# Clearing all attention operands on VectorE, and reordering the prologue of an attention and two-MoE kernel

### What is the reference?

```python
scores = scale * np.matmul(q, k.transpose(0, 1, 3, 2))      # (4, 8, 576, 576), head_dim 64
log_f = np.log(np.clip(f, 0.0001, 1.0))
cum = np.cumsum(log_f, axis=-1)
decay = cum[:, :, :, None] - cum[:, :, None, :]
scores = np.where(causal, -1000000000.0, scores + decay)
scores = scores - np.max(scores, axis=-1, keepdims=True)
attn = np.exp(scores)
attn = attn / (np.sum(attn, axis=-1, keepdims=True) + 1e-09)
x = np.matmul(attn, v)          # then to (2304, 512)
# MoE 1: cosine routing (expert_emb, tau), the best of 8 experts, gate * relu(x @ w1[e]) @ w2[e]
# MoE 2: routing by x @ w_gate, the best of 8 experts, gate * relu(x @ w1[e]) @ w2[e]
```

### Which lines change?

VectorE clears the operand rows of all three buffers (and the other constant tiles) before it clamps the gates; GpSimd clears none. ScalarE's dummy Exp stands directly behind the logarithm and reads ones_row, ahead of the first Q copy. VectorE's remainder of Q 0 is placed ahead of the scan, and the remainders of Q 1 and K 1 ahead of the minima of head 0. SyncE issues the loads of Q and K of head 1 ahead of V of head 0, and tau, the gate weights and V of head 1 ahead of the wait for the cumulative sum. The single semaphore s_dve, for which the first warm-up also waits, is now raised after the last clear.

```diff
@@ -301,17 +301,16 @@
                 sp.dma_start(x1[b * S + FT * P:(b + 1) * S, cols], o_rows[b % 2][0:LR, FT, cols]).then_inc(x1_stored, 16)
 
             load_qk(0)
+            load_qk(1)
             load_v(0)
-            load_qk(1)
             sp.dma_start(emb_s[:].rearrange("d h e -> d (h e)"), emb_t).then_inc(s_ins, 16)
+            sp.dma_start(tau_s[:], tau).then_inc(s_ins, 16)
+            sp.dma_start(wg_s[:], wg.rearrange("(c p) e -> p c e", p=P)).then_inc(s_ins, 16)
+            load_v(1)
             sp.wait_ge(s_dve, 1)
             sp.wait_ge(s_cum, 1)
             load_c(0)
-            sp.wait_ge(s_pool, 2)
             load_c(1)
-            sp.dma_start(tau_s[:], tau).then_inc(s_ins, 16)
-            sp.dma_start(wg_s[:], wg.rearrange("(c p) e -> p c e", p=P)).then_inc(s_ins, 16)
-            load_v(1)
 
             for h in range(HEADS):
                 if h + 2 < HEADS:
@@ -322,17 +321,14 @@
                     load_qk(h + 2)
                     if h > 0:
                         sp.wait_ge(t_done[QT - 1], h)
-                    else:
-                        sp.wait_ge(s_pool, 3)
                     load_c(h + 2)
                     if h > 0:
                         sp.wait_ge(pv_done, h)
                     load_v(h + 2)
                 if h == 0:
-                    sp.wait_ge(s_const, 1)
                     sp.dma_start(x1[TOK:TOK + 1, :], zrow[:]).then_inc(s_init, 16)
                     sp.dma_start(y1[TOK:TOK + 1, :], zrow[:]).then_inc(s_init, 16)
-                    sp.wait_ge(s_pool, 4)
+                    sp.wait_ge(s_pool, 2)
                     for m in range(2):
                         sp.dma_start(tab[m].rearrange("(p r) c -> p r c", p=P), tinit[:]).then_inc(s_init, 16)
                 if h >= HEADS - 2 * H and (h - HEADS) % 2 == 0:
@@ -608,6 +604,7 @@
         def _(act):
             act.wait_ge(s_ln, 1)
             act.activation(logf, logf, ACT.Ln).then_inc(s_ln, 1)
+            act.activation(sq_j[0:HEADS, 0, 0:1], ones_row[:, 0:1], ACT.Exp)
 
             def leading_q(h):
 
@@ -654,8 +651,6 @@
                 act.copy(whi[b][:, c, :], stage[:, c, :]).then_inc(w_hi[c], 1)
 
             leading_q(0)
-            act.wait_ge(s_ln, 2)
-            act.activation(sq_j[0:HEADS, 0, 0:1], logf[:, 0:1], ACT.Exp)
             leading_q(1)
             row_in(0)
 
@@ -761,13 +756,23 @@
                         linked[0] += 1
                 dve.wait_ge(dch, chain[0].get() if chain else linked[0])
 
-            link(dve.memset(qB[0][D:P, :].bitcast(F32), 0.0), dve.memset(kB[0][D:P, :].bitcast(F32), 0.0))
-            dve.memset(qB[0][CUM:CUM + 2, :].bitcast(F32), 1.0)
-            dve.memset(kB[0][ROW:ROW + 1, :].bitcast(F32), -1.0)
-            dve.memset(kA[0][:, S:SP_].bitcast(F32), 0.0)
-            dve.memset(kB[0][0:D, S:SP_].bitcast(F32), 0.0).then_inc(s_dve, 1)
-
-            link(dve.memset(ones_row, 1.0))
+            def operand_rows(a):
+
+                link(dve.memset(qB[a][D:P, :].bitcast(F32), 0.0), dve.memset(kB[a][D:P, :].bitcast(F32), 0.0),
+                     dve.memset(kA[a][:, S:SP_].bitcast(F32), 0.0), dve.memset(kB[a][0:D, S:SP_].bitcast(F32), 0.0))
+                dve.memset(qB[a][CUM:CUM + 2, :].bitcast(F32), 1.0)
+                return dve.memset(kB[a][ROW:ROW + 1, :].bitcast(F32), -1.0)
+
+            dve.memset(half[:], 0.5)
+            dve.memset(zrow[:], 0.0)
+            dve.memset(ones_row, 1.0)
+            operand_rows(0)
+            dve.memset(smin[:].bitcast(F32), 0.0)
+            dve.memset(o_t[:, S:SP_], 0.0)
+            dve.memset(probT[:, PT_AT[QT - 1]:], 0.0)
+            operand_rows(1)
+            operand_rows(2).then_inc(s_dve, 1)
+
             dve.wait_ge(s_f, 16)
             link(dve.tensor_scalar(logf, logf, 0.0001, 1.0, ALU.max, ALU.min))
             dve.sem_inc(s_ln, 1)
@@ -793,22 +798,18 @@
                                   ALU.subtract).then_inc(k_lo, 1)
 
             leading_k(0)
+            rest_q(0)
             dve.wait_ge(s_ln, 2)
             link(dve.tensor_tensor_scan(cum, ones_row, logf, 0.0, ALU.mult, ALU.add))
             link(dve.tensor_copy(cum_hl[:, 0, :], cum))
             dve.tensor_tensor(cum_hl[:, 1, :], cum, cum_hl[:, 0, :].bitcast(F32), ALU.subtract).then_inc(s_cum, 1)
-            rest_q(0)
             rest_k(0)
             leading_k(1)
+            rest_q(1)
+            rest_k(1)
             dve.wait_ge(s_pool, 1)
-            dve.memset(smin[:].bitcast(F32), 0.0)
-            dve.memset(o_t[:, S:SP_], 0.0)
-            dve.memset(probT[:, PT_AT[QT - 1]:], 0.0)
-            dve.memset(half[:], 0.5)
-            dve.memset(zrow[:], 0.0)
             dve.tensor_copy(iota8[:], iota_i[:])
-            link(dve.tensor_copy(identr[:], ident[:]))
-            dve.sem_inc(s_const, 1)
+            dve.tensor_copy(identr[:], ident[:]).then_inc(s_const, 1)
 
             def mins(h, j):
 
@@ -841,13 +842,8 @@
                                        emb_n[0:D, 3, :].unsqueeze(1).to_broadcast([D, H, E]), ALU.mult))
                 dve.sem_inc(s_embn, 1)
 
-            mins(0, 4)
-            rest_q(1)
-            mins(0, 3)
-            mins(0, 2)
-            mins(0, 1)
-            mins(0, 0)
-            rest_k(1)
+            for j in reversed(range(QT)):
+                mins(0, j)
             embeddings()
 
             def norm(h):
@@ -1122,19 +1118,7 @@
                 pool.wait_ge(k_hi, h + 1)
                 pool.tensor_copy(kB[a][0:D, 0:S], kA[a][0:D, 0:S].bitcast(F32)).then_inc(k_cp, 1)
 
-            def operand_rows(a):
-
-                plink(pool.memset(qB[a][D:P, :].bitcast(F32), 0.0))
-                plink(pool.memset(kB[a][D:P, :].bitcast(F32), 0.0))
-                plink(pool.memset(kA[a][:, S:SP_].bitcast(F32), 0.0))
-                plink(pool.memset(kB[a][0:D, S:SP_].bitcast(F32), 0.0))
-                plink(pool.memset(qB[a][CUM:CUM + 2, :].bitcast(F32), 1.0))
-                plink(pool.memset(kB[a][ROW:ROW + 1, :].bitcast(F32), -1.0))
-                pool.sem_inc(s_pool, 1)
-
-            operand_rows(1)
             copies(0)
-            operand_rows(2)
             copies(1)
             pool.iota(tok_i[:], pattern=[[S, B], [P, QT]], base=0, channel_multiplier=1)
             pool.affine_select(out=trib[:], in_=trib[:], compare_op=ALU.is_gt, fill=0.0, base=0,
```

### What does the profiler show before the change?

How to read it: one execution, slowest core, us unless ns; L and a number is a source line. 1 busy time by engine, 2 the same in 40 slices (tenths; PEclk the granted TensorE clock), 3 DMA queues, 4 the chain that set the end, 5 groups by cost and what they waited for, 6 DMA issues and landing times.

```text
span 968.3 us, 16409 instructions
## 1 busy us (share of the span) xinstructions
PE 905.5 (94%) x5244; PEld 725.4 (75%) x5245; DVE 549.9 (57%) x1512; ACT 403.2 (42%) x708; POOL 233.6 (24%) x299
## 2 busy tenths in 40 slices
PE   6999999999989669999999999985999999999996
PEld 6677677666666558888888888874888888888885
DVE  6655657647556507847667776741666243526633
ACT  2444444454543305534525552521555252525532
POOL 6111122212210342323232323222222112222211
PEclk7999999999988869999999999996999999999998
DMA  5242342443521047616245554521666124616110
GB/s 145 68 120 71 113 119 80 148 130 97 163 85 55 26 144 264 207 42 213 92 141 171 185 169 141 170 71 27 206 208 217 45 96 158 207 39 207 45 34 22
DMA packets 59242, 119.64 MB, mean 124 GB/s; under 512 B 11934, under 2 KB 20638, under 8 KB 59204
## 3 DMA queue, kind: packets, MB, share of 16 engines
q1 hardware_dynamic: 49476, 96.90, 31.2%
q0 software_dynamic: 9440, 22.18, 7.0%
q10 hardware_dynamic: 288, 0.07, 0.0%
HBM read 104.14 MB, written 17.99 MB: 126 GB/s over the span
## 4 chain that ended last, share of the span: by engine, by line
PE 87%; ACT 4%; DVE 3%; DMA 3%; issue 2%; POOL 1%; SPq 0%; POOLq 0%; DVEq 0%; ACTq 0%
PE ps L587 26%; PE ps L558 26%; PE ps L415 7%; PE ps L428 7%; PE ps L423 4%; PE ps L378 3%; PE ps L381 3%; PE ps L395 3%; PE ps L396 2%; PE ps L433 2%; ACT qB L629 2%; PE ps L383 1%; PE ps L405 1%; PE ps L399 1%; ACT o_rows L637 1%
## 5 line engine op out<-in xcount | busy, mean ns | idle before, releaser
L975 DVE TENSOR_TENSOR wlo<-stage,whi 128x1024 fp32r<-128x1024 f32 x136 | 160.0, 1221 | 36.9 <-ACT whi L654 35.2
L654 ACT CAST whi<-stage 128x1024 fp32r<-128x1024 f32 x136 | 133.7, 1056 | 0.1
L720 ACT ACTIVATE h_s<-ps 128x512 f32<-128x512 f32 x44 | 26.3, 598 | 224.6 <-PE ps L558 224.6
L623 ACT ACTIVATE probT<-ps 128x576 f32<-128x576 f32 (+4 forms) x160 | 66.2, 434 | 125.1 <-PE ps L399 114.7
L415 PE MATMUL ps<-probT,v_s 128*65 128x448 f32 (+4 forms) x384 | 111.8, 402 | 0.0
L558 PE MATMUL ps<-whi,xT_hi 128*128 128x512 f32 x352 | 96.8, 398 | 3.0 <-DVE xT_lo L1029 3.0
L587 PE MATMUL ps<-whi,hT_hi 128*128 128x512 f32 x352 | 99.4, 404 | 0.0
L587 PE MATMUL ps<-whi,hT_lo 128*128 128x512 f32 x352 | 99.2, 403 | 0.0
L558 PE MATMUL ps<-wlo,xT_hi 128*128 128x512 f32 x352 | 96.6, 397 | 0.0
L558 PE MATMUL ps<-whi,xT_lo 128*128 128x512 f32 x352 | 96.5, 397 | 0.0
L395 PE MATMUL ps<-qB,kB 97*128 97x288 f32 (+2 forms) x192 | 87.7, 461 | 7.9 <-ACT qB L629 7.7
(11 more groups left out here) (181 smaller groups left out, 1562.8 us busy)
## 6 DMA issues: line engine op xcount, KB each, us to landing
stage<-in_moe_w SPq DMA_DIRECT2D x128, 512.0 KB, 4.5
q_raw<-in_q SPq DMA_DIRECT2D x64, 144.0 KB, 3.2
k_raw<-in_k SPq DMA_DIRECT2D x64, 144.0 KB, 3.1
v_s<-in_v SPq DMA_DIRECT2D x32, 162.5 KB, 2.3
x<-o_rows SPq DMA_DIRECT2D x8, 512.0 KB, 3.0
kB<-cum_hl SPq DMA_DIRECT2D x64, 2.2 KB, 1.7
table<-entry POOLq DMA_INDIRECT x44, 2.2
table<-tinit SPq DMA_DIRECT2D x2, 288.0 KB
```

The costliest lines, as they stand in the source:

```text
L623: act.activation(probT[0:M, PT_AT[t]:PT_AT[t] + S - t * P], ps[0:M, T_AT[t]:T_AT[t] + S - t * P], ACT.Exp, scale=-1.0).then_inc(exps_done, 1)
L654: act.copy(whi[b][:, c, :], stage[:, c, :]).then_inc(w_hi[c], 1)
L975: dve.tensor_tensor(wlo[b][:, c, :], stage[:, c, :], whi[b][:, c, :].bitcast(F32), ALU.subtract).then_inc(w_lo[c], 1)
```

### How long did it take before?

| what | us |
|---|---|
| median of 3 runs (lowest, highest) | 969.89 (968.5, 972.29) |
| profiled execution, its own time | 969.89 |
| its span | 968.3 |
| PE, DVE, ACT, POOL busy | 905.5, 549.9, 403.2, 233.6 |
| first DVE clear starts | 1.15 |
| clamp of the gates starts | 4.71 |
| both parts of the cumulative sum are written | 10.05 |
| first by-query matmul of head 0 | 12.64 |
| first by-key matmul of head 0 | 21.64 |

### What did the forecast say?

The prediction took one prologue chain, from the clamp to the first by-key matmul, to set the end: 7.9 us later at the first score matmul, less 1.0 given back, +6.9, less 0.4, +6.5; 976.2 us, range 973.4 to 978.8.

### Faster or slower?

Slower: a run takes 1.0% more time than it did.

The changed kernel takes 1.0101 times the time of the kernel before (95% interval 1.0077 to 1.0127), which is 9.8 us of 969.9. More runs of the changed kernel are on record: with them it has 27, with a median of 979.50 us (973.31 to 985.58). So the loss in the whole time is known to about 2.5 us only. The profiled execution of the changed kernel took 977.94 us.

The account below looks back on a forecast made before the run.

Parts of the forecast that it names:

- the chain that ends the prologue: Prologue: clamp, logarithm, scan, high and low parts, transfer into kB, first score matmul (12.64 us), first by-key matmul (21.64 us).
- the clears ahead of the clamp: VectorE, prologue: two more operand sets 5.6 us, zero row and small clears about 0.8; clamp starts near 11.1, 6.4 later.
- a prologue d us later ends the kernel d us later: From the first by-key matmul heads follow on TensorE in fixed rhythm, so prologue delay d becomes about d at the end.
- the scan and the two parts of the sum: Prologue, after the remainder of Q 0: scan 1.34 us and two parts 1.3, giving the cumulative sum at 18.0 against 10.05.
- what the moved remainders give back: Around the minima: remainder of K 1 no longer behind them, 0.75 us; Q 1 no longer between, 0.2; together 1.0.
- the zero row with the small clears: VectorE ahead of the clamp: these clears add about 0.8 us.
- casts without contention: Last term of the sum: some 0.4 us less for casts that run without contention, from +6.9 to +6.5.
- the clamp's 0.45 us instead of 0.90: VectorE, prologue: the clamp takes about 0.5 us without GpSimd's contention, 0.90 before.
- The part between the end of the logarithm and the scan: ScalarE and VectorE, prologue: Exp table and dummy 1.5 us, Q copy 0.7, remainder of Q 0 0.9.
- the transfer: From cumulative sum to first score matmul: 2.5 us, putting that matmul at about 20.5 us, 7.9 later.
- The strongest counter-case: VectorE clears faster with GpSimd quiet, TensorE keeps its high clock: returns 3 to 4 us, 972.5; no separate chance.

### Why the kernel became slower, and by more than the forecast

**The main cause.** The clears of operand sets 1 and 2 were put on VectorE ahead of the clamp of the gates, the first link of the chain that ends the prologue. On GpSimd they had run beside it. They take 6.08 us and account for 5.09 of the 9.41 us by which the prologue grew. With those clears alone put back on GpSimd the first by-key matmul of head 0 (the start of the regular part of the kernel) came at 25.96 us instead of 31.05, and the ratio to the kernel before fell from 1.0101 (1.0077 to 1.0127) to 1.0052 (1.0028 to 1.0076); before the change it was at 21.64 us. With the clears left on VectorE but placed behind the clamp it came at 25.26 us and the ratio was 1.0038 (1.0008 to 1.0069), so the place is at fault, not the engine's total work; of the two sets one ran there while VectorE would have waited for ScalarE, the other behind the work that the by-key matmul needs.

**The second cause.** The scan of the gates waits for work that it does not need. ScalarE loads the Exp table (1.28 us, 13.10 to 14.38) directly behind the logarithm and then copies Q 0, and VectorE's remainder of Q 0, which needs that copy, stands ahead of the scan. From the end of the logarithm to the start of the scan 0.43 us passed before and 2.91 after. With only this order put back the first by-key matmul came at 28.17 us, 2.88 earlier; the ratio, 1.0082 (1.0048 to 1.0115), does not tell it apart from the changed kernel. Two moves were undone together there, the early Exp and the early remainder. The rows suggest that the remainder is the one that has to go: without it nothing on VectorE ahead of the scan waits for ScalarE's copy (it waited 2.29 us), while with it and the Exp in its old place the scan would still start near 14.5 us (an estimate: logarithm until 13.08, copy 0.6, remainder 0.76) instead of 13.11. No run shows either alone. Both parts put back together gave 7.93 of the 9.41 us. The Trainium skill, page "ScalarE: Activation LUTs", section "What ACT_TABLE_LOAD costs", gives about 1283 ns for the load and about 1380 ns more for a drain. The trace agrees on the load and shows no such drain here: the logarithm ends at 13.08, the load runs from 13.10 to 14.38, and Exp starts at 14.39.

**The direction and the mechanism of the forecast were right.** It named the chain, the clears ahead of the clamp, the table load and the remainder of Q 0 ahead of the scan, and said that a prologue d us later ends the kernel d us later. The by-key matmul moved by 9.41 us, 0.97% of 969.9, and the ratio is 1.0101 (1.0077 to 1.0127). One link of the chain before was another: the logarithm ended at 6.38 us, but VectorE's first copy of K, which waited for its load, ran from 6.43 and held the scan until 6.81 to 6.89. The clamp therefore had some 0.4 us of slack before; the forecast added up start times from the clamp on, so this did not spoil its sum.

**The step that failed is the size of the terms on the chain.** The forecast moved the by-key matmul by 6.5 us (the terms give 976.4 us; it stated 976.2, with a range of 973.4 to 978.8), and it moved by 9.41. 1.0101 times 969.9 is 979.7 us; the median of ten, 977.73, lies inside the range, so in the whole time the miss is small beside the spread, and it is the milestone that shows it. Three assumptions were mis-sized: that the scan and the two parts of the sum run undisturbed (1.0 us, and 0.4 subtracted once more), what the moved remainders give back (0.9), and the clears (0.8). The missing 2.9 us in detail:

- One set of clears was taken as 2.8 us and takes 3.10 (5.78 to 8.88 us), because the gaps between clears, mostly 0.08 to 0.18 us each, were not all counted. Two sets took 6.08 us, not 5.6, and the zero row with the small clears 1.07, not 0.8. The clamp starts at 11.86 us, not 11.1: 0.76 us.
- The scan with the two parts of the cumulative sum was taken as 2.6 us and takes 3.60 (15.99 to 19.59 us): 1.0 us. The two parts were taken to run undisturbed because GpSimd no longer clears; but GpSimd's copies of Q and K fall there, as they did before, when the two parts took 0.74 and 1.10 us at 8.18 and 8.95 us. They took 0.74 and 1.09 us now, and 0.45 and 0.75 us with GpSimd idle, in the kernel that clears on VectorE behind the clamp. The scan itself took 1.70 us, not 1.34; why is open. The forecast subtracted another 0.4 us for casts without contention; the one gain of this kind, the clamp's 0.45 us instead of 0.90, was in its sum already.
- The remainders of Q 1 and K 1 ahead of the minima were to give back 1.0 us. From the first by-query matmul of head 0 (its scores serve the row minima) to the first by-key matmul it took 9.00 us before and 8.91 after. The remainder of K 1 is 0.75 us long, but TensorE turned the minima into a row for 0.64 us meanwhile, and waited only 0.27 us on its account. Put back alone, the move was worth 0.23 us. A term was credited with its duration instead of with the wait that it caused.
- The part between the end of the logarithm and the scan was sized well (3.1 forecast, 2.91 measured), as was the transfer (2.5 forecast, 2.55 measured).

**The strongest counter-case** was that VectorE's clears would run faster with GpSimd quiet and that TensorE, with its warm-up ending nearer to the scores, would keep its high clock. Neither came, and the warm-up ended farther from the scores, not nearer. The wide clear took 0.54 us at 2.42 us with GpSimd busy and 0.54 at 8.88 with GpSimd idle. TensorE was granted 0.50 of full speed (1.2 GHz) at its first score matmul, after 4.15 us of idling behind the warm-up burst; before the change it had idled 2.51 us and was at full speed (2.4 GHz) there. In the kernel before it fell to 0.50 within the next 1.4 us, so this cost little: the by-query scores took 4.39 us instead of 4.15. A little came back behind the prologue: the clock was at full speed again 0.5 us behind the first by-key matmul, and before only 1.9 us behind it, so that the first matmul of head 1 came 8.78 us later and not 9.41. A clear's time goes with its columns and not with its partitions: 576 columns took 0.54 us on 64 partitions or on two, and 640 took 0.59 on 64 or on one. The Trainium skill, page "VectorE: DVE Perf Modes", section "Zero memsets can be issued as uint32 (trn2)", says that a memset takes one cycle per element whatever the type. The trace agrees that the columns set the time; 576 of them took 0.54 us, a tenth less than the 0.60 that an estimate from that page's rule and its 0.96 GHz gives.

**What stayed small or open.** With the clears, the logarithm chain and the remainders all put back, the by-key matmul came at 22.11 us, 0.47 from the kernel before; the earlier loads and the small clears ahead of the clamp are in that rest and were not separated. The moved remainders depend on their surroundings: ahead of the minima they cost 1.01 us at the by-key matmul while GpSimd still clears, because the remainder of K 1 waits for a GpSimd copy, and gain 0.23 when it does not. The profiled executions differ by 8.1 us in span, less than the 9.41 at the first by-key matmul. The distance is 8.78 us at the first matmul of head 1, still 8.8 at the last by-key matmul (331.1 against 322.3), so the heads carry it through unchanged, and 8.0 at the last matmul of the expert layers. The first step is that of the clock told above; what took the last 0.8 us was not settled. The interval of the ratio, 7.5 to 12.3 us, holds all of these. No kernel tried was faster than the kernel before.

### What carries over to other kernels?

Work moved from an engine beside the critical chain to the one that starts it costs most of its time when it stands ahead of that chain (here 5.1 us for 6.1 us of clears), even if the engine has idle time a few us later; look for the wait behind the chain's first link and put it there, as far as it fits. Where an engine takes its instructions in order, an instruction that waits for another engine, placed ahead of the chain, adds that engine's queue to the chain. Credit a removed instruction with the wait that another engine had for it, not with its duration.

### What was not expected of the hardware?

The scan took 1.70 us in the kernels where the remainder of Q 0 runs directly ahead of it on VectorE, and 1.34 us where it does not, with GpSimd's copies beside it in both cases; what makes the 0.36 us was not tried. VectorE's casts and subtractions slowed beside GpSimd's copies: a cast of 32x576 took 0.74 us instead of 0.45, and a subtraction 1.09 instead of 0.75. The clamp slowed beside GpSimd's clears as well: 0.38 and 0.45 us with GpSimd idle, 0.74 to 0.90 while GpSimd cleared. VectorE's own clears did not (0.54 us for 576 columns either way).
